# First weight loads on ScalarE's queue, piece scaling on ScalarE and GpSimd, the reciprocal behind two search steps, the low half of x2 on GpSimd

## What was changed

The first loads of weights move from SyncE's list to ScalarE's, w_in in two loads of 2 MB instead of four of 1 MB and two slots later; wo2 and the first half of w3 are issued only after q and k have landed, and the weight product starts at slot 4 instead of 2. SyncE waits for two copied score tiles before it loads the second half of q and k. The high half of a piece is followed on ScalarE by scaling part of the float32 piece in place, GpSimd scales the rest and subtracts; VectorE keeps a quarter of each piece from number 12 on and nothing of the first 12. ScalarE's scaling of v in place moves to GpSimd. VectorE's reciprocal of the row sums stands two search passes later. The low half of x2 is made on GpSimd by a scaling and a subtraction, instead of one instruction of VectorE.

```diff
-PRODUCTS_IN_SLOT = {2: 2, 3: 2, 4: 2, 5: 2, 6: 2, 7: 2, 8: 1, 9: 2, 11: 2, 12: 2, 13: 1, 14: 2, 15: 1, 16: 2, 17: 2,
-                    18: 1, 19: 2, 20: 2}
+PRODUCTS_IN_SLOT = {4: 2, 5: 2, 6: 2, 7: 2, 8: 2, 9: 2, 10: 2, 11: 2, 12: 1, 13: 2, 14: 2, 15: 2, 16: 2, 17: 1, 18: 2,
+                    19: 2, 20: 2}
 PRODUCT_SLOTS = [slot for slot, n in PRODUCTS_IN_SLOT.items() for _ in range(n)]
 assert len(PRODUCT_SLOTS) == 4 * WBLK
 
 PRODUCT_COPIES = {PRODUCT_SLOTS[4 * i + 3] + 1: i for i in range(WBLK)}
-W_IN_LOADS = {3: 0, 4: 1, 5: 2, 6: 3}
+W_IN_LOADS = {5: 0, 6: 1}
 W2_LOADS = {9: 0, 10: 1}
...
-    def early(a, i):
-
-        if i < STORED:
-            return a[:, :, 0, :]
-        return a[:, 0:PIECE // KD]
-
-    def late(a, i):
-
-        if i < STORED:
-            return a[:, :, 1:KD, :]
-        return a[:, PIECE // KD:PIECE]
+    def lowered_by_vector(a):
+
+        return a[:, 0:PIECE // 4]
+
+    def scaled_by_scalar(a, i):
+
+        return a[:, :, 0:KD // 2, :] if i < STORED else a[:, PIECE // 4:5 * PIECE // 8]
+
+    def scaled_by_gpsimd(a, i):
+
+        return a[:, :, KD // 2:KD, :] if i < STORED else a[:, 5 * PIECE // 8:PIECE]
+
+    def lowered_by_gpsimd(a, i):
+
+        return [a[:, u, :, :] for u in range(2)] if i < STORED else [a[:, PIECE // 4:PIECE]]
...
-    def early(a, i):
-
-        if i < STORED:
-            return a[:, :, 0, :]
-        return a[:, 0:PIECE // KD]
-
-    def late(a, i):
-
-        if i < STORED:
-            return a[:, :, 1:KD, :]
-        return a[:, PIECE // KD:PIECE]
+    def lowered_by_vector(a):
+
+        return a[:, 0:PIECE // 4]
+
+    def scaled_by_scalar(a, i):
+
+        return a[:, :, 0:KD // 2, :] if i < STORED else a[:, PIECE // 4:5 * PIECE // 8]
+
+    def scaled_by_gpsimd(a, i):
+
+        return a[:, :, KD // 2:KD, :] if i < STORED else a[:, 5 * PIECE // 8:PIECE]
+
+    def lowered_by_gpsimd(a, i):
+
+        return [a[:, u, :, :] for u in range(2)] if i < STORED else [a[:, PIECE // 4:PIECE]]
...
                 load_q(0, 0)
                 load_k(0, 0)
-                sp.dma_start(wo2[:, :, :], wo2_d.rearrange("(j p) n -> p j n", p=P)).then_inc(w3_loaded[0], 16)
-                load_w3(0)
                 sp.wait_ge(zeros_set, 2)
                 load_v(0)
-                load_w3(1)
+                sp.wait_ge(s_copied, 2)
                 load_q(0, 1)
                 load_k(0, 1)
-                see_second(0, 0, KD)
 
             def step(slot):
...
+            def load_w_in(half):
+
+                act.dma_start(w_in_whole[:, 2 * half:2 * half + 2, :],
+                              w_in_d[2 * half * P:2 * (half + 1) * P, :].rearrange("(k p) n -> p k n", p=P)
+                              ).then_inc(w_in_loaded, 16)
+
+            def load_w3(half):
+
+                cols = slice(half * FF2 // 2, (half + 1) * FF2 // 2)
+                act.dma_start(w3t[:, :, cols], w3t_d.rearrange("(j p) i -> p j i", p=P)[:, :, cols]).then_inc(w3_loaded[half], 16)
+
+            def see_second(n, first, last):
+
+                if n == 1:
+                    act.wait_ge(magnitudes_set, 2)
+                act.dma_start(weight2[:, first:last, :],
+                             (w1_d, w2_d)[n][first * P:last * P, :].rearrange("(k p) n -> p k n", p=P)).then_inc(w1_seen, 16)
+
+            def begin_loads():
+
+                act.wait_ge(q_loaded[0], 32)
+                act.wait_ge(k_loaded[0], 16)
+                act.dma_start(wo2[:, :, :], wo2_d.rearrange("(j p) n -> p j n", p=P)).then_inc(w3_loaded[0], 16)
+                load_w3(0)
+
+            def load(slot):
+
+                if slot == 2:
+                    load_w3(1)
+                if slot == 3:
+                    see_second(0, 0, KD)
+                if slot in W_IN_LOADS:
+                    load_w_in(W_IN_LOADS[slot])
+                if slot in W2_LOADS:
+                    half = W2_LOADS[slot]
+                    see_second(1, 2 * half, 2 * half + 2)
...
                 act.activation(piece_place(i, 0), piece_source(i), ACT.Copy, scale=piece_scale(i)).then_inc(piece_high, 1)
+                act.wait_ge(piece_high, i + 1)
+                part = scaled_by_scalar(piece_source(i), i)
+                act.activation(part, part, ACT.Copy, scale=piece_scale(i)).then_inc(piece_scaled[0], 1)
...
                 by = v_scale[:, b % 2:b % 2 + 1]
                 act.activation(vs[0][:, :, cols], vn[:, :, cols], ACT.Copy, scale=by).then_inc(v_high, 1)
-                act.activation(vn[:, :, cols], vn[:, :, cols], ACT.Copy, scale=by).then_inc(v_high, 1)
...
                     set_magnitudes(MAGNITUDE_SLOTS[slot])
+                load(slot)
...
             act.activation(th[:, 0, 0:1], ones[:, 0:1], ACT.Tanh)
             act.wait_ge(zeros_set, 2)
+            begin_loads()
...
-            def low_x2(c):
-
-                dve.wait_ge(x2_high, c + 1)
-                nc.vector.scalar_tensor_tensor(x2p[1][:, :, :], x2s[:, :, :], x2_scale[:, 0:1], x2p[0][:, :, :],
-                                               ALU.mult, ALU.subtract).then_inc(x2_low, 1)
-
             def low_piece(i):
 
+                if i < STORED:
+                    return
                 dve.wait_ge(piece_high, i + 1)
-                nc.vector.scalar_tensor_tensor(early(piece_place(i, 1), i), early(piece_source(i), i), piece_scale(i),
-                                               early(piece_place(i, 0), i), ALU.mult, ALU.subtract
-                                               ).then_inc(piece_low[i % 2], 1)
+                nc.vector.scalar_tensor_tensor(lowered_by_vector(piece_place(i, 1)), lowered_by_vector(piece_source(i)),
+                                               piece_scale(i), lowered_by_vector(piece_place(i, 0)), ALU.mult,
+                                               ALU.subtract).then_inc(piece_low[i % 2], 1)
...
-                if low_for is not None:
-                    low_x2(low_for)
...
-                invert(Tile(slot - 2))
                 search(new, 2)
                 search(old, 6)
+                invert(Tile(slot - 2))
...
-                pool.wait_ge(v_high, 4 * b + 2 * g + 2)
+                pool.wait_ge(v_high, 2 * b + g + 1)
                 cols = slice(g * HG * D, (g + 1) * HG * D)
+                pool.tensor_scalar(vn[:, :, cols], vn[:, :, cols], v_scale[:, b % 2:b % 2 + 1], 1.0, ALU.mult, ALU.mult
+                                   ).then_inc(v_normed, 1)
+                pool.wait_ge(v_normed, 2 * b + g + 1)
                 pool.tensor_tensor(vs[1][:, :, cols], vn[:, :, cols], vs[0][:, :, cols], ALU.subtract
                                    ).then_inc(v_low[g], 1)
+
+            def low_x2(c):
+
+                pool.wait_ge(x2_high, c + 1)
+                pool.tensor_scalar(x2s[:, :, :], x2s[:, :, :], x2_scale[:, 0:1], 1.0, ALU.mult, ALU.mult
+                                   ).then_inc(x2_normed, 1)
+                pool.wait_ge(x2_normed, c + 1)
+                pool.tensor_tensor(x2p[1][:, :, :], x2s[:, :, :], x2p[0][:, :, :], ALU.subtract).then_inc(x2_low, 1)
...
-                source = late(piece_source(i), i)
-                pool.tensor_scalar(source, source, piece_scale(i), 1.0, ALU.mult, ALU.mult).then_inc(piece_scaled, 1)
-                pool.wait_ge(piece_scaled, i + 1)
-                pool.tensor_tensor(late(piece_place(i, 1), i), source, late(piece_place(i, 0), i),
-                                   ALU.subtract).then_inc(piece_low[i % 2], 1)
+                part = scaled_by_gpsimd(piece_source(i), i)
+                pool.tensor_scalar(part, part, piece_scale(i), 1.0, ALU.mult, ALU.mult).then_inc(piece_scaled[1], 1)
+                for scaled in piece_scaled:
+                    pool.wait_ge(scaled, i + 1)
+                for low, source, high in zip(lowered_by_gpsimd(piece_place(i, 1), i),
+                                             lowered_by_gpsimd(piece_source(i), i),
+                                             lowered_by_gpsimd(piece_place(i, 0), i)):
+                    pool.tensor_tensor(low, source, high, ALU.subtract).then_inc(piece_low[i % 2], 1)
...
+                low_for = period_at(slot, X2_SPREAD + 2)
+                if low_for is not None:
+                    low_x2(low_for)
                 if slot - 1 in V_SPLITS:
                     low_v(*V_SPLITS[slot - 1])
```

More of the change, by code:

```diff
@@ L360, in build @@
     v_summed, w_out_loaded = sem("v_summed"), sem("w_out_loaded")
+    v_normed = sem("v_normed")
     v_scaled, v_high, v_low = sem("v_scaled"), sem("v_high"), [sem("v_low0"), sem("v_low1")]
@@ L368, in build @@
     piece_low = [sem("piece_low0"), sem("piece_low1")]
-    piece_scaled, piece_stored = sem("piece_scaled"), [sem(f"piece_stored{i}") for i in range(4)]
+    piece_scaled, piece_stored = [sem("piece_scaled0"), sem("piece_scaled1")], [sem(f"piece_stored{i}") for i in range(4)]
     ident_set, zeros_set = sem("ident_set"), sem("zeros_set")
@@ L385, in build @@
```

(11 more changed lines are left out.)

## The program it belongs to

```python
def _attn_ref(q, k, v):                      # 4 x 8 x 576 x 64 each
    scores = scale * np.matmul(q, k.transpose(0, 1, 3, 2))
    kth = np.partition(scores, -32, axis=-1)[..., -32:-31]
    scores = np.where(scores >= kth, scores, -1000000000.0)
    scores = scores - np.max(scores, axis=-1, keepdims=True)
    attn = np.exp(scores)
    attn = attn / (np.sum(attn, axis=-1, keepdims=True) + 1e-09)
    return np.matmul(attn, v)
def _moe_ref(x, w_in, w_out):                # x 2304 x 512, w_in 512 x 2048
    h = x @ w_in
    return (h * (1.0 / (1.0 + np.exp(-1.702 * h)))) @ w_out
def _moe2_ref(x, w1, w2, w3, w_out):         # w1, w2 512 x 1024, w3 1024 x 1024
    return ((x @ w1) * (x @ w2)) @ w3 @ w_out
```

## Baseline

| what | value |
|---|---|
| median time, 3 runs | 1067.27 us (1065.55 to 1071.16) |
| the profiled execution's own time | 1069.15 us |
| its span | 1067.4 us |
| TensorE busy | 952.6 us (89%) |
| VectorE busy | 876.0 us (82%) |
| ScalarE busy | 714.4 us (67%) |
| GpSimd busy | 589.8 us (55%) |
| granted TensorE clock, mean | 0.968 of full speed |
| DMA, mean | 154 GB/s, 164.50 MB |

### One profiled run, no edit

How to read it: one execution, slowest core, us unless ns; L and a number is a source line. 1 busy time by engine, 2 the same in 40 slices (tenths; PEclk the granted TensorE clock), 3 DMA queues, 4 the chain that set the end, 5 groups by cost and what they waited for, 6 DMA issues and landing times.

```text
span 1067.4 us, 21906 instructions
## 1 busy us (share of the span) xinstructions
PE 952.6 (89%) x7672; PEld 650.8 (61%) x7676; DVE 876.0 (82%) x1972; ACT 714.4 (67%) x1462; POOL 589.8 (55%) x826
## 2 busy tenths in 40 slices
PE   4668878787668999999899989999999999999998
PEld 1223345454445666776667767676677667787776
DVE  5688899999989999998999999989999999331020
ACT  3587776796877677777776678768876687442122
POOL 1354377777798555655775556546765566422111
PEclk9888988999889999999999999999999999999999
DMA  9963589977455654785467557763666357623364
GB/s 318 325 176 69 123 232 300 279 180 173 101 159 131 155 125 107 202 183 114 96 145 172 105 107 185 194 132 86 148 146 149 86 116 143 136 77 86 90 176 135
DMA packets 252174, 164.50 MB, mean 154 GB/s; under 512 B 196000, under 2 KB 208288, under 8 KB 251552
## 3 DMA queue, kind: packets, MB, share of 16 engines
q1 hardware_dynamic: 252064, 163.10, 62.5%
HBM read 102.76 MB, written 13.11 MB: 109 GB/s over the span
## 4 chain that ended last, share of the span: by engine, by line
PE 53%; DVE 14%; ACT 10%; issue 9%; POOL 8%; DMA 5%; SPq 1%; POOLq 0%; ACTq 0%; DVEq 0%
PE ff_ps L737 42%; PE x_T_ps L691 4%; PE scores_ps L672 4%; DVE search L1097 2%; DVE top L1094 2%; DVE search L1103 2%; DVE top L1086 2%; DMA w_T<-w_T_in 2%; DMA probs_T<-prob_rows 2%; POOL g_low L1378 1%; ACT prob_rows L890 1%; ACT scores L862 1%; DMA piece<-w 1%; POOL prob_rows L1356 1%; POOL scores L1354 1%
## 5 line engine op out<-in xcount | busy, mean ns | idle before, releaser
L737 PE MATMUL ff_ps<-x_high,w_ring 128*128 128x288 f16 x1024 | 199.0, 286 | 1.5 <-ACT x_out L917 1.1
L1356 POOL TENSOR_TENSOR prob_rows<-scores,prob_rows 128x576 f16<-128x576 f32 x144 | 184.8, 1283 | 12.0
L890 ACT ACTIVATE prob_rows<-scores,inverse_total 128x576 f16<-128x576 f32 x144 | 111.0, 771 | 58.3 <-DVE inverse_total L1114 47.6
L842 ACT ACTIVATE scores<-scores_ps 128x576 f32<-128x576 f32 x144 | 92.4, 642 | 81.0 <-POOL prob_rows L1356 54.5
L737 PE MATMUL ff_ps<-x_low,w_ring 128*128 128x288 f16 x512 | 146.4, 286 | 0.0
L737 PE MATMUL ff_ps<-x_T_high,w_in_high 128*128 128x288 f16 x448 | 131.5, 294 | 15.1 <-DVE gate L1127 10.9
L672 PE MATMUL scores_ps<-keys,queries 64*64 64x288 f32 (+1 forms) x1280 | 107.0, 442 | 38.5 <-ACT scores L842 29.9
L737 PE MATMUL ff_ps<-x_T_low,w_in_high 128*128 128x288 f16 x448 | 131.2, 293 | 0.0
L737 PE MATMUL ff_ps<-x_T_high,w_in_low 128*128 128x288 f16 x448 | 131.2, 293 | 0.0
L737 PE MATMUL ff_ps<-g_high,w_out_high 128*128 128x288 f16 x448 | 128.5, 287 | 0.0
L1378 POOL TENSOR_TENSOR ab_low<-gate,ab_high 128x288 f16<-128x288 f32 x64 | 46.9, 734 | 147.2 <-ACT ab_high L957 147.1
(11 more groups left out here) (120 smaller groups left out, 2176.7 us busy)
## 6 DMA issues: line engine op xcount, KB each, us to landing
w_ring<-second_weights SPq DMA_DIRECT2D x192, 256.0 KB, 3.0
queries<-q_T SPq DMA_DIRECT2D x32, 288.0 KB, 4.4
keys<-k_T SPq DMA_DIRECT2D x8, 576.0 KB, 6.4
out<-y_out SPq DMA_DIRECT2D x32, 144.0 KB, 2.4
w_T<-w_T_in SPq DMA_DIRECT2D x2, 2048.0 KB, 17.2
v_rows<-v_rows_in SPq DMA_DIRECT2D x4, 1024.0 KB, 6.7
w_in_whole<-w_in SPq DMA_DIRECT2D x4, 1024.0 KB, 16.4
piece<-w SPq DMA_DIRECT2D x8, 512.0 KB, 5.4
```

Source lines behind the costliest of these rows:

```text
L737: last = nc.tensor.matmul(out, stationary[i], moving[j], start=first and n == 0, stop=last_one and n == 2)
L842: act.activation(sc[:, t.ring(RING), :].rearrange("p (a b) -> p a b", a=2), ps[:, :, 0:HALF], ACT.Copy).then_inc(s_copied, 1)
L890: act.activation(rows[:, rows_place(t), 0, 0:S], sc[:, t.ring(RING), :], ACT.Copy, scale=rinv[:, r:r + 1]).then_inc(prob_high, 1)
L1356: pool.tensor_tensor(rows[:, rows_place(t), 1, 0:S], row, rows[:, rows_place(t), 0, 0:S], ALU.subtract).then_inc(prob_low, 1)
```

## Timing with the edit

The kernel now needs 2.9% more time.

| | before | after |
|---|---|---|
| median time | 1066.41 us (1064.87 to 1071.16) | 1097.48 us (1096.41 to 1101.32) |
| span of the profiled execution | 1067.4 us | 1094.6 us |
| VectorE busy | 876.0 us | 847.3 us |
| GpSimd busy | 589.8 us | 619.9 us |
| ScalarE busy | 714.4 us | 717.9 us |

The ratio is 1.029, with a 95% interval of 1.0249 to 1.0332: slower by about 31 us, where 23 us less had been forecast. VectorE lost 28.7 us of work, as it was meant to, and GpSimd gained 30.1 us. So the work was moved, and the time went the wrong way.

What follows compares the result with a forecast made beforehand. It took VectorE as the fuller engine in the pieces, with loads and ScalarE also limiting, and VectorE and TensorE as nearly full in the middle. 8 + 8 + 10 - 3 = 23 us less gave 1044 us, range 1028 to 1064 us.

Steps and rivals of the forecast that it cites:

- The start: Opening of the kernel: with weight loads in another list, transposes of probabilities go out when rows are ready; 8 us less.
- The pieces: Stage splitting the weight pieces: VectorE loses twelve small instructions, 13 us, and part of a 13.8 us wait; 8 us less.
- VectorE is the fuller engine: Premise for the stage of the pieces, with loads and ScalarE also limiting; 8 us less counted there.
- The middle: VectorE and TensorE nearly full: VectorE loses five 1.95 us instructions and most of 16.7 us of waits; 10 us less.
- may hand part of the wait on: In the middle, ScalarE gets the reciprocal later and may pass on part of the wait; no separate size given.
- The tail: End of the kernel: the last x2's low half lies near the path, GpSimd needs two passes for one; 3 us more.
- The other side: First loads hold ScalarE some 5 us each, GpSimd delays probabilities every chunk: about 1075 us; chance of over 0.5% slower 0.08.

## Review

### Why the prediction was wrong

**The main cause.** The kernel became 31 us slower where 23 us less had been forecast. Each of the four parts into which the change was divided costs time by itself, and the most expensive is x2's low half on GpSimd, which holds GpSimd for 3.60 us in one go while the next tile's probabilities wait for it. With that part alone the kernel rose from 1068.4 to 1085.3 us; taken back out of the full change it gave 10.5 of the 31 us. The late reciprocal alone cost 7.6 us, the new loads alone 5.8 us, the pieces and the scaling of v alone 7.1 us. These sum to 37 us, more than the 31 us, because x2 and the reciprocal overlap: the two together, alone, cost 17.4 us, no more than x2. With both put back in the full change 16 us stayed, near the 13 us of the loads, pieces and v. The reading that fits x2, the reciprocal and v is that VectorE, though 96% busy in the middle, was not short of throughput: it ran in a ring with ScalarE and GpSimd (a row of scores goes from ScalarE to VectorE, to GpSimd, and ScalarE can copy new scores only into a row that GpSimd has done with), and the change lengthened the other two's part of it. The loads are another matter, told next.

**The start: 8 us less, predicted from transposes that wait behind loads in one engine's list.** The list was not what held the one that ScalarE waited for, even in the kernel before: it was issued at 31.0 us, as soon as its row was written, and landed 16.4 us later. The transpose behind it did stand in the list: it was issued 7.4 us after its row was ready. With the loads in ScalarE's list the transposes were issued on time and took as long: issued at 45.2 us, one let ScalarE go on at 60.4 us. ScalarE's waits for them rose from 9.8 to 15.1 us, as there were now two of them, and the new loads alone, with the later weight product that belongs to them, made the kernel 5.8 us slower. Where the loads are put does matter: with x2's low half and the reciprocal put back, issuing the two loads of w_in two slots later brought the kernel from 1083.9 to 1075.9 us, and a transpose issued at about the same time landed in 3.3 us instead of 18.5 us. The profiled execution then waited at a later transpose, so the size of this gain is not settled. The DMA engines were as full as before (310 against 320 GB/s in the first 40 us). This is what the Trainium skill says in "DMA: Bandwidth & Descriptors", section "Issuing engines are not separate DMA queues": DMAs from different issuing engines end on the same 16 DMA engines and interleave. The traces agree: a transpose took 16.4 us beside loads from its own list and 15.2 us beside loads from ScalarE's.

**The pieces: 8 us less, from 13 us of VectorE's small instructions.** VectorE's busy time fell as foreseen, but the time did not. With the pieces' division and v's scaling alone the kernel was 7.1 us slower. In 130 to 330 us VectorE waited 20.3 us for the row sums instead of 7.8 us, which eats up the 13 us; ScalarE had 0.62 to 0.72 us more to do for each of 28 pieces ahead of the exponentials, the likely reason. In that kernel's trace the start of a tile lagged by 2.2 us behind the kernel before where the pieces end (tile 48), so the pieces gained nothing, and most of the 7.1 us came later, where of this part only v's scaling on GpSimd was left. The step that failed is "VectorE is the fuller engine", read as "it sets the pace". Also, GpSimd's subtractions grew by a third only for the first twelve pieces, and the durations of VectorE's small instructions were not all work, as told at the end.

**The middle: 10 us less, from 1.95 us of x2 a chunk and the waits for the row sums.** Both halves failed, and this term was the furthest off: between tiles 39 and 143 of the 144, counted from 0 and timed by VectorE's first pass on each, the kernel fell 21.5 us further behind the kernel before. The prediction counted what VectorE gets rid of and put GpSimd's time in the middle at nothing. The low half of x2 takes GpSimd 1.22 + 2.38 us, and while it runs the maximum and the probabilities of the next tile wait; in the slot in which v's low half follows, 8.4 us pass instead of 3.3 us, and the tile comes 5 us late. With x2's low half one slot later, where GpSimd had four low halves of gates to make, the kernel was worse by another 11.5 us, of which 4.8 us stood in the trace before tile 40, where the two programs do the same. The Trainium skill, "GPSIMD Engine Reference", section "4.1 Engine selection", puts GpSimd at about half of VectorE's speed for elementwise work with two inputs; here the trace has 2.38 us for GpSimd's two-input step against 1.42 us for VectorE's one instruction in the tail, 1.7 times as long, and GpSimd needs its scaling of 1.22 us besides. The reciprocal behind two search passes did not remove the wait: in the full change VectorE's wait for the row sums fell only from 16.7 to 15.1 us. Alone, the late reciprocal raised ScalarE's wait for the reciprocal from 25.2 to 58.7 us in the middle, and VectorE's waits at its gates from 1.7 to 16.3 us, and made the kernel 7.6 us slower. The prediction said that ScalarE "may hand part of the wait on" and priced it at nothing; it handed on more than all of it. Only in the first stage did it help, by some 7 us in one trace.

**The tail: 3 us more.** This was right in mechanism and size. The x2 of the last chunk took 3.6 us instead of 1.42 us between ScalarE's high half and TensorE's first unit, TensorE waited 2.7 us for it instead of 0.3 us, and the stage behind the last tile grew by 3.5 us (by 1.2 us with x2's low half back on VectorE).

**The other side.** The prediction named, as the strongest way to be slower, ScalarE held by issuing loads together with GpSimd delaying the probabilities, at about 1075 us. The second half of it is what happened, at 1097 us. The first is not: ScalarE took 0.38 and 0.43 us to issue the two loads of w_in. The range, up to 1064 us, and a chance of 0.08 for slower gave this way too little room: GpSimd's slack slot by slot was never read, only its share of busy time, 55%.

### What to carry to other kernels

When engines pass each tile round in a ring, look for the receiving engine's slack in the very slot into which an instruction is moved; here GpSimd's busy share over the span, 55%, said nothing of it. Before moving, read the receiver's timeline in the slot and what the next engine waits for behind it. A wait moved down one engine's list is not removed: if another engine needs the result, the wait turns up there, and behind it at every instruction that stands after it in that engine's list. Moving loads to another engine's list changed which list they stand in, not what shares the DMA engines with them; moving them in time changed which transpose was held.

### What the runs showed of the hardware

VectorE's quarter of a later piece, 128x256 with two inputs in SBUF, had a median of 759 ns for w_in and 1210 ns for w_out before (466 to 1577 ns), and of 468 ns for both after. Before, it ran while GpSimd subtracted: this is one such place in the kernel before, from the timeline.

```profile
135.13 1.64 POOL L1386 TENSOR_TENSOR piece_split<-piece,piece_split 128x768 f16<-128x768 f32 x1
...
135.96 1.10 DVE L1262 SCALAR_TENSOR_TENSOR piece_split<-piece,scale,piece_split 128x256 f16<-128x256 f32 x1
136.76 0.46 POOL L1334 TENSOR_SCALAR threshold_over_maximum<-top 128x1 f32<-128x1 f32 x1
```

VectorE's instruction takes 0.63 us longer than the 0.47 us elsewhere, and ends 0.3 us after GpSimd's subtraction, which ends at 136.77 us. The Trainium skill, "SBUF — State Buffer", section "Who interferes with whom", has the rule: a VectorE instruction with two SBUF inputs contends with a GpSimd instruction that reads SBUF, and the order of issue decides which of them is blocked. The trace agrees, on both sides: x2's low half took VectorE 1.95 us at 523.1 us, beside GpSimd's work, and 1.42 us in the tail, where GpSimd was idle; and GpSimd's 128x1 maximum, which it started at 523.8 us, took 1.40 us instead of 0.30 us. Beside each of the five x2 low halves from 320 to 900 us the maximum took 1.39 or 1.40 us. No run isolates it. So some of the 1.1 us that the prediction took for work was probably waiting for GpSimd.

The start of these kernels seems to vary. At tile 39 the kernel with x2's low half one slot later lags 4.8 us more than the whole change, though nothing in them differs up to there; and the kernel with x2's low half and the reciprocal both put back ran from 1081.3 to 1090.9 us. Differences of a few us that arise in the first 60 us should be read from several runs.
